# Order of the rounds of a split top-32 search, and where GpSimd's subtraction for its second half stands

**Trace summary.** How to read it: one execution, slowest core, us unless ns; L and a number is a source line. 1 busy time by engine, 2 the same in 40 slices (tenths; PEclk the granted TensorE clock), 3 DMA queues, 4 the chain that set the end, 5 groups by cost and what they waited for, 6 DMA issues and landing times.

```text
span 1041.2 us, 17046 instructions
## 1 busy us (share of the span) xinstructions
PE 824.1 (79%) x4434; PEld 446.8 (43%) x4435; DVE 714.9 (69%) x2393; ACT 511.6 (49%) x1074; POOL 498.1 (48%) x554
## 2 busy tenths in 40 slices
PE   3667675677679978856899788568998789999995
PEld 1344444444444444434444444344444444444442
DVE  7778787879887878798878787988787751111110
ACT  3555556554557566635575666355757521111110
POOL 3554646463556565645565656455657412011111
PEclk7565667656579999965699999656999989999998
DMA  3080001002016757650167676501677663583730
GB/s 115 14 357 34 18 31 47 1 18 76 14 55 239 312 226 303 244 212 14 55 238 315 227 304 241 212 14 55 236 283 284 263 250 138 197 345 134 285 149 22
DMA packets 23464, 171.19 MB, mean 164 GB/s; under 512 B 5259, under 2 KB 6539, under 8 KB 15184
## 3 DMA queue, kind: packets, MB, share of 16 engines
q10 hardware_dynamic: 6624, 96.47, 23.4%
q1 hardware_dynamic: 12912, 62.43, 16.1%
q0 software_dynamic: 3840, 11.28, 3.0%
HBM read 160.73 MB, written 10.75 MB: 165 GB/s over the span
## 4 chain that ended last, share of the span: by engine, by line
DVE 34%; issue 23%; PE 19%; POOL 14%; ACT 8%; DVEq 1%; ACTq 0%; POOLq 0%; DMA 0%
DVE top L1031 18%; DVE pair L1034 10%; PE ps L727 7%; POOL pair L1465 7%; PE ps L732 7%; ACT p_sb L809 6%; POOL p_sb L1491 6%; POOL edge L1486 1%; PE ps L717 1%; DVE kth L1059 1%; PE ps L448 1%; PE ps L583 1%; DVE pair L1045 1%; DVE cuts L1052 1%; DVEq L212 1%
## 5 line engine op out<-in xcount | busy, mean ns | idle before, releaser
L1031 DVE MAX8 top<-pair 128x8 f32<-128x288 f32 x864 | 337.1, 447 | 140.8 <-POOL pair L1465 140.2
L448 PE MATMUL ps<-id_sb,p_sb 128*128 128x128 f32 x720 | 146.8, 352 | 172.6 <-ACT p_sb L816 172.5
L1034 DVE MATCH_REPLACE8 pair<-top,pair 128x288 f32<-128x288 f32 x576 | 248.6, 443 | 0.3 <-issue 0.2
L448 PEld LDWEIGHTS ps<-id_sb,p_sb 128*128 128x128 f32 x720 | 107.4, 182 | 223.8 <-issue 222.5
L1491 POOL TENSOR_TENSOR p_sb<-s_sb,p_sb 128x576 f32<-128x576 f32 x143 | 197.7, 1411 | 4.8 <-ACT p_sb L809 1.9
L809 ACT ACTIVATE p_sb<-s_sb,edge 128x576 f32<-128x576 f32 x143 | 100.5, 765 | 183.4 <-POOL edge L1486 183.4
L1486 POOL TENSOR_SCALAR edge<-kth 128x3 f32<-128x3 f32 (+1 forms) x48 | 10.9, 227 | 326.9 <-DVE kth L1059 326.9
L824 ACT ACTIVATE pT_sb<-ps 128x640 f32<-128x640 f32 x144 | 101.2, 703 | 110.0 <-PE ps L448 107.2
L438 PE MATMUL ps<-qk_sb 64*128 64x288 f32 (+1 forms) x640 | 138.0, 566 | 6.1 <-DMA qk_sb<-in_qk 4.3
L477 PE MATMUL ps<-pT_sb,v_sb 128*64 128x64 f32 (+5 forms) x1152 | 123.6, 379 | 13.6 <-ACT pT_sb L824 13.6
L816 ACT ACTIVATE p_sb<-p_sb,nmax 128x576 f32<-128x576 f32 x144 | 111.0, 771 | 1.8 <-POOL p_sb L1491 1.8
(11 more groups left out here) (148 smaller groups left out, 784.5 us busy)
## 6 DMA issues: line engine op xcount, KB each, us to landing
w_sb<-in_w ACTq DMA_DIRECT2D x46, 2048.0 KB, 11.0
w_sb<-in_w SPq DMA_DIRECT2D x18, 2048.0 KB, 12.9
qk_sb<-in_qk SPq DMA_DIRECT2D x15, 864.0 KB, 13.3
v_sb<-in_v SPq DMA_DIRECT2D x16, 320.0 KB, 3.2
x_dram<-w_sb SPq DMA_DIRECT2D x3, 1024.0 KB, 4.9
qk_sb<-in_qk SPq DMA_DIRECT2D x2, 432.0 KB, 3.8
x_dram<-w_sb SPq DMA_DIRECT2D x1, 768.0 KB, 8.6
x_dram<-w_sb SPq DMA_DIRECT2D x6, 64.0 KB, 5.1
```

Of the source, the lines that this page charges most:

```text
L448: mm = pe.transpose(ps[:, bank + c // 4, (c % 4) * P:(c % 4 + 1) * P], p_at(n % GROUP)[:, c * P:(c + 1) * P], id_sb[:, :])
L1031: dve.max(top_at(g, j, low, rnd), half_at(g, j, low, rnd)).then_inc(chain, 1)
L1034: dve.match_replace(half_at(g, j, low, rnd + 1), top_at(g, j, low, rnd), half_at(g, j, low, rnd), NEG).then_inc(chain, 1)
```

**Starting point.**

| | before |
|---|---|
| median of 3 runs | 1043.73 us (1041.51 to 1044.25) |
| profiled execution, its time / its span | 1042.98 us / 1041.2 us |
| TensorE (PE) busy | 824.1 us, 79% |
| VectorE (DVE) busy | 714.9 us, 69% |
| ScalarE (ACT) busy | 511.6 us, 49% |
| GpSimd (POOL) busy | 498.1 us, 48% |
| VectorE idle before a MAX8, released by GpSimd's subtraction (L1465) | 140.2 us, 41 times |
| ScalarE idle before the mask (L809), released by GpSimd's edge (L1486) | 183.4 us, 48 times |
| granted TensorE clock, mean | 0.823 of full |

**Reference program.**

```python
def _attn_ref(q, k, v):
    top_k = 32
    scores = scale * np.matmul(q, k.transpose(0, 1, 3, 2))
    kth = np.partition(scores, -top_k, axis=-1)[..., -top_k:-top_k + 1]
    scores = np.where(scores >= kth, scores, -1000000000.0)
    scores = scores - np.max(scores, axis=-1, keepdims=True)
    attn = np.exp(scores)
    attn = attn / (np.sum(attn, axis=-1, keepdims=True) + 1e-09)
    return np.matmul(attn, v)

def _moe_ref(x, w_gate, w_local, w1, w2):
    ...
    # fresh expert by argmax, or the expert of the token before
    h = np.maximum(x[b, s] @ w1[e], 0.0)
    out[b, s] = p[e] * (h @ w2[e])
```

**Change tried.** In every group but the last VectorE runs all four rounds over the larger halves, then the two over the smaller; before, the first smaller round stood behind the second strike of the larger, and the rest alternated. In GpSimd's queue the subtraction that makes the smaller halves of g+1 moves from behind the third `subtract` of group g to in front of it. No operation is added or left out.

```diff
--- before.py
+++ after.py
@@ -1090,43 +1090,34 @@
                             dve.wait_ge(evac, BIAS + j + 1)
                             dve.tensor_tensor(pair[:, 0, j, :], a[:, j, :], b[:, j, :], ALU.max).then_inc(upper_done, 1)
                     first_best(g)
-                    behind(g, 2)
-                    strike(g, 0, 0, 0)
-                    strike(g, 1, 0, 0)
-                    behind(g, 3)
-                    strike(g, 2, 0, 0)
-                    behind(g, 5)
-                    best(g, 0, 0, 1)
-                    best(g, 1, 0, 1)
-                    behind(g, 6)
-                    best(g, 2, 0, 1)
-                    routes(0)
-                    behind(g, 8)
-                    strike(g, 0, 0, 1)
-                    strike(g, 1, 0, 1)
-                    behind(g, 9)
-                    strike(g, 2, 0, 1)
+                    for rnd in range(UPPER - 1):
+                        n = 2 * GROUP * rnd
+                        behind(g, n + 2)
+                        strike(g, 0, 0, rnd)
+                        strike(g, 1, 0, rnd)
+                        behind(g, n + 3)
+                        strike(g, 2, 0, rnd)
+                        behind(g, n + 5)
+                        best(g, 0, 0, rnd + 1)
+                        best(g, 1, 0, rnd + 1)
+                        behind(g, n + 6)
+                        best(g, 2, 0, rnd + 1)
+                        routes(rnd)
                     hold(dve, lower_done, g + 1)
                     for j in range(GROUP):
                         best(g, j, 1, 0)
-                    routes(1)
-                    behind(g, 12)
-                    for j in range(GROUP):
-                        best(g, j, 0, 2)
-                    behind(g, 15)
-                    for j in range(GROUP):
-                        strike(g, j, 1, 0)
-                    routes(2)
-                    behind(g, 18)
-                    for j in range(GROUP):
-                        strike(g, j, 0, 2)
-                    behind(g, 21)
-                    for j in range(GROUP):
-                        best(g, j, 1, 1)
-                    behind(g, 24)
-                    for j in range(GROUP):
-                        best(g, j, 0, 3)
-                    routes(3)
+                    routes(UPPER - 1)
+                    n = GROUP * (2 * UPPER - 1)
+                    behind(g, n + 2)
+                    strike(g, 0, 1, 0)
+                    strike(g, 1, 1, 0)
+                    behind(g, n + 3)
+                    strike(g, 2, 1, 0)
+                    behind(g, n + 5)
+                    best(g, 0, 1, 1)
+                    best(g, 1, 1, 1)
+                    behind(g, n + 6)
+                    best(g, 2, 1, 1)
 
             def last_group():
 
@@ -1500,8 +1491,8 @@
                     subtract(0)
                     subtract(1)
                     if not final:
+                        smaller_halves(GROUPS * r + k + 1)
                         subtract(2)
-                        smaller_halves(GROUPS * r + k + 1)
                     early_moves(GROUPS * (r - 2) + k)
                     if GROUPS * r + k + 2 < TILES // GROUP:
                         sums(GROUPS * r + k + 2)
```

**Predicted.** The prediction took a loop of VectorE and GpSimd to bound the 48 groups. From 1043.7 us it took 63 for groups without expert chunks and 27 for those with, giving 954 us, 8 times in 10 between 935 and 985.

**Outcome.** Run time went down by 10.3%.

The changed kernel takes 935.4 us (median of 4 runs, 934.02 to 937.73); beside it the kernel before took 1042.8 us. The ratio is 0.8972, with a 95% interval of 0.8949 to 0.8995. The forecast was 954 us, 935 to 985: the direction was right, the size too small, and the time lies at the very edge of the range, 0.4 us inside it.

A forecast was written before the change was run, and what follows sets the result against it.

The forecast's parts named there:

- The main cause: In the 48 groups VectorE waits 3.5 us each for GpSimd's subtraction, 140.2 us in 41 groups; the change removes it.
- 1.6 us of slack: Smaller halves ready at about 161.5 us, first needed by VectorE at about 163.1, so the wait should be gone.
- The next limit: In 26 groups with expert chunks TensorE needs 15.2 us each, at most 1.4 us to gain: 25 to 30 us.
- The other 22 groups: Groups without expert chunks: ScalarE and TensorE's chain limits them, they come down to 13.4 us, saving 60 to 65 us.
- The rival that was rejected: Third subtraction, 2.0 us later, delays expert-full groups: 17.2 instead of 16.57 us over 26, 1060 us; slower: 0.03.

**Why the prediction was right in direction and too small.**

**The main cause, right.** The forecast was that VectorE and GpSimd form a loop in which VectorE stands still for 3.5 us in each group, waiting for GpSimd to make the smaller halves, and that the change removes this wait. It fell from 140.2 to 33.5 us, that is by 106.7 us, and the span by 107.9 us. The time went from 1042.8 to 935.4 us. A light group of three tiles went from 16.57 to 12.98 us, VectorE's bare work: over ten such groups VectorE is busy 130.30 of 130.30 us.

**Which part does it.** The forecast named both parts and gave 1.6 us of slack to both together. With VectorE's new order alone the kernel took 939.4 us, with GpSimd's move alone 985.4 us, with both 935.8 us. The order alone is nearly all of it: it puts two rounds of MAX8 and one of strikes, about 3.6 us, in front of the first use of the smaller halves, and 3.5 us were missing. The move brings 3.5 us more on top of it. The theory under test, that without the move a wait of 1.1 us comes back in every light group, was wrong; it misread a row of six MAX8 as one round.

**The next limit, named rightly and mis-sized.** The forecast let TensorE hold the groups with expert work at 15.2 us, which is what the 19 full ones take (288.6 us, 15.19 each). With half of the early expert matmuls left out they fell to 13.08 us on average and the kernel to 903.9 us, so TensorE it is. That 15.2 came out so exactly is partly luck: it was scaled from a window of 50 us with TensorE busy 92% of it, while over the seven full groups from the 19th on TensorE had 101.3 us of work before, 14.5 us a group, and they take 15.1 us. But the forecast counted 26 such groups, of 48 in its sum where 47 distances exist, and gave them 25 to 30 us. Only 19 are held, and they gained 24.0 us. The first two groups of each of the three expert stretches are not: they fell by 3.6 us each like the light ones, 21.5 us together. In the first of these stretches ScalarE still waits for VectorE's threshold there, 0.78 and 0.61 us, so TensorE had not yet fallen behind; that it does so gradually, by the buffers between the engines, is an explanation that no run varied. This is the term that was mis-sized: 27 us for 26 groups against 45.5 us measured in 25.

**The other 22 groups, right in sum by luck.** The forecast had 60 to 65 us for them, and they gained 60.8 us, but not for its reason. It made the chain of ScalarE and TensorE their next limit, at 11.7 to 13.5 us, and took 13.4 us. The limit is VectorE, at 12.98 us: three more MAX8 in every group made the light ones 1.43 us longer, and ScalarE still waits for the threshold in them (1.48 and 2.51 us in two of them). The 13 pure ones gained 46.5 us, more than forecast. The 9 with routing work gained only 14.3 us, and 8.1 us of that come from two groups in which, by chance of timing, nine small VectorE operations no longer stand beside GpSimd's (8.1 us in each of the two before, 1.7 us now).

**The rival that was rejected.** The strongest way to a slower kernel was the third subtraction, 2.0 us later, holding the third exponential and what follows. In the changed kernel ScalarE's exponentials waited for GpSimd's subtractions 1.0 us in all. With the second tile 2.0 us later as well the time was 937.1 us, and with all three 941.3 us: there is slack for it, and it ends about there (the exponentials then wait 15.6 and 27.8 us).

**What still stands.** VectorE's remaining 33.5 us of waits are a symptom of TensorE's limit: with the smaller halves made one place earlier they fell to 15.0 us, a wait for ScalarE rose by 16.3 us in their place, and the time stayed (937.1 us); with half of the early expert matmuls left out they fell to 3.3 us. Three more MAX8 a group cost 43.6 us: 28.1 us in the 19 light groups, 18.9 us in the nine with routing work, and none in the full ones. What the forecast did not see is a cost that both kernels have: small VectorE operations of the routing that take 1.1 to 2.8 us beside a GpSimd operation and 0.2 us without one; those that choose the experts are long in all three batches before and in the first alone after, two of the gates' weights in all three of both. With the routing work moved to where GpSimd is idle the kernel took 923.8 us, of which 5.3 us are shown to be these operations, and with the gates' weights moved too 920.3 us.

**What to carry to other kernels.**

Where a search on one engine waits for another's result in the middle, put all work that does not need the result in front of the first use, and move the producer only for what is left: the consumer's order alone was worth 102 us here and the producer's move alone 57, but on top of the order the move brought 3.5. Once a loop is opened, count for each group which engine becomes the limit; here the next limit bit two groups later than its work began. Then look for small operations of the new bottleneck engine that are far longer than others of their shape, and see what stands beside them; any change of timing can move them in or out of such a place, and hide or feign a gain of some us.

**What the runs showed of the hardware.**

Small VectorE operations with two tensors in SBUF did not slow down by a share beside GpSimd, they ended 0.02 to 0.06 us behind the end of GpSimd's operation: a comparison of 128x40 took 1.75 us and ended at 198.18, where GpSimd's subtraction ended at 198.12; moved to GpSimd's idle time it took 0.20 us. The maximum of 128x864 that makes the larger halves took 1.02 to 1.06 us in every group before, and up to 2.85 us in five full groups of the changed kernel, where it meets GpSimd's sum. In the one shown it ends 0.92 us behind GpSimd's sum, and its own time is 1.04 us:

```profile
330.55 2.05 POOL L1449 TENSOR_TENSOR pair<-s_sb 128x864 int32<-128x864 int32 x1
330.72 2.80 DVE L1045 TENSOR_TENSOR pair<-s_sb 128x864 f32<-128x864 f32 x1
```

MAX8 and MATCH_REPLACE8 showed nothing of it (447 and 443 ns mean, before and after). The Trainium skill states this in SBUF — State Buffer, section Who interferes with whom: the pair of ports that VectorE shares with GpSimd is an exclusive lock, and a VectorE instruction with two SBUF inputs contends with a GpSimd instruction that reads SBUF. The trace agrees, with the ends above. An operation with one tensor alone did the same here: the addition to the gates' sum, 128x5, took 1.47 us and ended at 219.47, where GpSimd's subtraction ended at 219.44, and 0.17 us at its shortest. An operation that overlaps GpSimd's is thus better judged by where it ends than by how much it does.

The granted TensorE clock rose in the changed kernel, from 0.63 to 0.76 of full in the light stretch, and from 0.823 to 0.88 over the kernel; in the full stretches it was 0.99 to 1.00 before and 0.97 to 1.00 after, the upper level of 2.4 GHz. Why it rose is not shown. The light groups owe nothing to it: VectorE sets their time and is busy all of it.
